# Query features of the later pairs transposed in 32x32 blocks on VectorE and moved by DMA

### What is the reference?

```python
def phi(x):                                  # x scaled by D ** -0.25
    h = x @ omega.T - sum(x * x, -1) / 2     # 128 features from 64 dims
    return exp(h - max(h, -1)) / sqrt(128)

q_p, k_p = phi(q), phi(k)                    # (4, 8, 576, 128)
kv, z = k_p.T @ v, sum(k_p, tokens)
x = (q_p @ kv) / (q_p @ z + 1e-6)            # to (2304, 512)
h = x @ w_in;  x = (h * clip(h + 3, 0, 6) / 6) @ w_out
h = x @ w_in2; x = (h * sigmoid(1.702 * h)) @ w_out2      # d_ff 2048
```

### Which lines change?

For the eleven later pairs the query features (a 128x1152 tile, nine groups of 128 columns) are transposed by VectorE in blocks of 32x32 into `q_blocks`; sixteen DMAs (twelve issued by SyncE, four by ScalarE) then put each block of 32 partitions into its place in the tile's memory; ScalarE casts the high part from there, VectorE subtracts for the low part. The TensorE transposes of these pairs go, the tails' too. The host rotates the second head's tokens, so that the tail group lies between the two heads.

```diff
-UNITS = (("q", "tail"), (), ("k",), ("turn0",), ("turn1",), ("kv",), ("nd0",), ("nd1",))
+UNITS = (("q", "tail"), ("cross",), ("k",), (), (), ("parts0", "kv", "parts1"), ("nd0",), ("nd1",))
...
+        def block_move(i, j):
+            to = phi_a[KQ][j * 32:(j + 1) * 32, :].rearrange("p (g c) -> p g c", g=GROUPS)
+            blocks = q_blocks[i * 32:(i + 1) * 32, :].rearrange("p (g c) -> p g c", g=GROUPS)
+            return to[:, :, i * 32:(i + 1) * 32], blocks[:, :, j * 32:(j + 1) * 32]
...  # SyncE
+            def moves(a):
+                sp.wait_ge(crossed, 2 * (a - LEAD) + 2)
+                for i in range(4):
+                    for j in range(4):
+                        if j != i:
+                            sp.dma_start(*block_move(i, j)).then_inc(moved[i], 16)
...
+                if a is not None and LEAD <= a:
+                    moves(a)
...  # TensorE
-                elif a >= LEAD:
-                    pe.wait_ge(exp_done, banks_to(a, "tail", 0) if h == 0 else banks_to(a, "k", 0))
...
-                nc.tensor.transpose(bank[:, 0:P], tile_of(a, KQ, 0, ST), ident[:])
+                if a < LEAD:
+                    nc.tensor.transpose(bank[:, 0:P], tile_of(a, KQ, 0, ST), ident[:])
...
-                elif what in ("turn0", "turn1"):
-                    turn(a, int(what == "turn1"))
...  # ScalarE
+            def moves(a):
+                act.wait_ge(crossed, 2 * (a - LEAD) + 2)
+                for i in range(4):
+                    nc.scalar.dma_start(*block_move(i, i)).then_inc(moved[i], 16)
+
+            def high_features(a, h):
+                for i in range(4):
+                    act.wait_ge(moved[i], 64 * (a - LEAD + 1))
+                nc.scalar.activation(q_hi[:, h, :], phi_a[KQ][:, h * S:(h + 1) * S], ACT.Copy).then_inc(turned_out, 1)
...
                 for a, what in now:
-                    if what in ("nd0", "nd1"):
+                    if what in ("nd0", "nd1", "parts0"):
                         attend(a, what)
...  # VectorE
+            def cross(a):
+                split_at = ST * FEAT
+                dve.wait_ge(exp_done, banks_to(a, "q", 0))
+                nc.vector.transpose(q_blocks[:, 0:split_at], phi_a[KQ][:, 0:split_at]).then_inc(crossed, 1)
+                dve.wait_ge(exp_done, banks_to(a, "tail", 0))
+                nc.vector.transpose(q_blocks[:, split_at:2 * S], phi_a[KQ][:, split_at:2 * S]).then_inc(crossed, 1)
+
+            def low_features(a, h):
+                dve.wait_ge(turned_out, 2 * a + h + 1)
+                nc.vector.tensor_tensor(q_lo[:, h, :], phi_a[KQ][:, h * S:(h + 1) * S], q_hi[:, h, :].bitcast(F32),
+                                        ALU.subtract).then_inc(q_lo_ready, 1)
...
                 low(n)
+                for a, what in now:
+                    if what == "cross":
+                        attend(a, what)
...  # host
+        y[LEAD:, 1] = np.roll(y[LEAD:, 1], full * P - S, axis=1)
```

More of the change, by code:

```diff
@@ L85, in build @@
         state_lo = sb("state_lo", [P, 4, D], F32R)
-        q_lo = sb("q_lo", [P, 2, S], F32R)
+        blocks_base = nc.sbuf_base
+        q_blocks = sb("q_blocks", [P, 2 * S])
         half_norm = sb("half_norm", [P, 2, 2, GROUPS])
         row_max, h_max, bias = (sb(name, [P, 2, GROUPS]) for name in ("row_max", "h_max", "bias"))
-        q_hi = nc.alloc_sbuf_tensor_at("q_hi", [P, 2, S], F32R, offset=(phi_base + 31) // 32 * 32)
+        q_lo = nc.alloc_sbuf_tensor_at("q_lo", [P, 2, S], F32R, offset=(phi_base + 31) // 32 * 32)
+        q_hi = nc.alloc_sbuf_tensor_at("q_hi", [P, 2, S], F32R, offset=(blocks_base + 31) // 32 * 32)
         at = (lo_base + 31) // 32 * 32 + (J // 2) * 512 * 4
@@ L124, in build @@
         turned_out = sem("turned_out")
+        crossed = sem("crossed")
+        moved = [sem(f"moved{i}") for i in range(4)]
         q_lo_ready = sem("q_lo_ready")
@@ L268, in tile_of @@
         def tile_of(a, kind, h, t):
+            if kind == KQ and a >= LEAD:
+                g = ST if t == ST else h * (ST + 1) + t
+                return phi_of(a, KQ)[:, g * FEAT:(g + 1) * FEAT]
             if t == ST:
@@ L599, in numerator @@
                     pe.wait_ge(turned_out, 2 * a + 2)
-                    if a == LEAD - 1:
+                if a == LEAD - 1:
+                    if half == 0:
                         pe.wait_ge(gated, 2)
-                else:
-                    pe.wait_ge(tails_out, a + 1)
-                    if a == LEAD - 1:
+                    else:
+                        pe.wait_ge(tails_out, a + 1)
                         pe.wait_ge(x_written, 2 * a)
@@ L620, in attend @@
                     projection(a, what)
-                elif what in ("turn0", "turn1"):
-                    turn(a, int(what == "turn1"))
                 elif what == "kv":
                     key_values(a)
-                else:
+                elif what in ("nd0", "nd1"):
                     numerator(a, int(what == "nd1"))
@@ L783, in attend @@
                     exps_of(a, what)
-                elif what in ("turn0", "turn1"):
-                    turned_head(a, int(what == "turn1"))
+                elif what == "cross":
+                    moves(a)
+                elif what in ("parts0", "parts1"):
+                    high_features(a, int(what == "parts1"))
                 elif what in ("nd0", "nd1"):
@@ L904, in _ @@
                 for a, what in now:
-                    if what not in ("nd0", "nd1"):
+                    if what not in ("nd0", "nd1", "parts0"):
                         attend(a, what)
@@ L969, in keep @@
                     return
-                den, num = sums[:, :, D:D + 1].to_broadcast([P, 2, D]), sums[:, :, 0:D]
-                tails, q = bank[:, 0:P].rearrange("p (h s) -> p h s", h=2), q_hi[:, :, ST * P:S]
+                den, num, made = sums[:, :, D:D + 1].to_broadcast([P, 2, D]), sums[:, :, 0:D], highs_to(a - 1)
                 nc.vector.tensor_copy(state_hi[:, 1:3, :], den).then_inc(high_set, 1)
                 nc.vector.tensor_copy(state_hi[:, 0:4:3, :], num).then_inc(high_set, 1)
-                nc.vector.tensor_copy(q, tails).then_inc(high_set, 1)
@@ L975, in keep @@
-                dve.wait_ge(high_set, 3 * (a - LEAD + 1) + 1)
+                dve.wait_ge(high_set, made + 1)
                 nc.vector.tensor_tensor(state_lo[:, 1:3, :], den, state_hi[:, 1:3, :].bitcast(F32), ALU.subtract)
-                dve.wait_ge(high_set, 3 * (a - LEAD + 1) + 2)
+                dve.wait_ge(high_set, made + 2)
                 nc.vector.tensor_tensor(state_lo[:, 0:4:3, :], num, state_hi[:, 0:4:3, :].bitcast(F32), ALU.subtract).then_inc(state_ready, 1)
-                dve.wait_ge(high_set, 3 * (a - LEAD + 1) + 3)
@@ L980, in keep @@
-                nc.vector.tensor_tensor(q_lo[:, :, ST * P:S], tails, q.bitcast(F32), ALU.subtract).then_inc(tails_out, 1)
+                if a < LEAD:
+                    tails, q = bank[:, 0:P].rearrange("p (h s) -> p h s", h=2), q_hi[:, :, ST * P:S]
+                    nc.vector.tensor_copy(q, tails).then_inc(high_set, 1)
+                    dve.wait_ge(high_set, made + 3)
+                    nc.vector.tensor_tensor(q_lo[:, :, ST * P:S], tails, q.bitcast(F32), ALU.subtract).then_inc(tails_out, 1)
@@ new lines, in highs_to @@
+            def highs_to(a):
+                return 2 * (a - LEAD + 2) + 1 if a >= LEAD - 1 else 0
+            def cross(a):
[4 more added lines that the diff above has]
+                nc.vector.transpose(q_blocks[:, split_at:2 * S], phi_a[KQ][:, split_at:2 * S]).then_inc(crossed, 1)
@@ L1054, in attend @@
                         take_tails(a - 1)
-                elif what in ("turn0", "turn1"):
-                    turned_low(a, int(what == "turn1"))
+                elif what == "cross":
+                    cross(a)
+                elif what in ("parts0", "parts1"):
+                    low_features(a, int(what == "parts1"))
             def split(c, blocks_k=range(KC), part=None):
@@ L1143, in _ @@
                         normalise(a, 0)
-                    elif what in ("kv", "turn0", "turn1"):
+                    elif what == "kv":
                         attend(a, what)
@@ L1157, in _ @@
                         normalise(a, 0)
-                    else:
+                    elif what != "cross":
                         attend(a, what)
                 low(n)
+                for a, what in now:
+                    if what == "cross":
+                        attend(a, what)
                 if n == 0:
@@ L1187, with in_order @@
     pairs, full = B * H // 2, S // P
+    def in_order(x):
+        y = x.reshape(pairs, 2, S, Dh).copy()
+        y[LEAD:, 1] = np.roll(y[LEAD:, 1], full * P - S, axis=1)
+        return y
     def cols(x):
-        return np.ascontiguousarray(x.transpose(0, 1, 3, 2).reshape(pairs, 2 * Dh, S))
+        return np.ascontiguousarray(in_order(x).transpose(0, 1, 3, 2).reshape(pairs, 2 * Dh, S))
     def tiles(x):
-        y = x.reshape(pairs, 2, S, Dh)
```

(1 more changed line is left out.)

### Where does the old version spend its time?

The page is one execution under the profiler, slowest core; times in us unless marked ns, Lnnn a source line. Parts: engine busy times, 40 slices in busy tenths (PEclk is TensorE's granted clock), DMA queues, the critical chain, the costliest instruction groups (busy, mean ns, idle before and its releaser), DMA issues.

```text
span 930.4 us, 13097 instructions
## 1 busy us (share of the span) xinstructions
PE 923.9 (99%) x5130; PEld 785.9 (84%) x5130; DVE 419.3 (45%) x801; ACT 378.8 (41%) x869; POOL 170.6 (18%) x182
## 2 busy tenths in 40 slices
PE   8999999999999999999999999999999999999998
PEld 8988888888888888888889988888888888888898
DVE  6966667655656566532233532242224222422322
ACT  6856565445445454432235732232223222322322
POOL 1765654212122110000007820000000000000000
PEclk9999999999999999999999999999999999999999
DMA  8644341221212210000004600010001000100000
GB/s 273 188 118 132 98 133 27 64 64 39 55 36 64 55 35 14 13 33 1 1 1 137 181 1 1 1 46 1 1 0 46 1 1 0 46 1 1 16 31 24
DMA packets 44254, 46.01 MB, mean 49 GB/s; under 512 B 25120, under 2 KB 25760, under 8 KB 44192
## 3 DMA queue, kind: packets, MB, share of 16 engines
q1 hardware_dynamic: 43680, 44.42, 16.3%
q10 hardware_dynamic: 512, 0.75, 0.3%
HBM read 40.44 MB, written 4.72 MB: 49 GB/s over the span
## 4 chain that ended last, share of the span: by engine, by line
PE 96%; DVE 1%; POOL 1%; DMA 1%; ACT 1%; issue 0%; ACTq 0%; DVEq 0%; POOLq 0%
PE acc L682 14%; PE acc L684 14%; PE acc L683 14%; PE hid L656 11%; PE hid L632 10%; PE hid L657 10%; PE att L657 4%; PE att L656 4%; PE att L632 4%; PE att L569 3%; PE att L531 3%; PE att L553 1%; PE acc L531 1%; PE att L517 1%; PE att L614 1%; PE att L616 1%
## 5 line engine op out<-in xcount | busy, mean ns | idle before, releaser
L682 PE MATMUL acc<-g_hi,w_out_hi 128*128 128x512 f32 (+1 forms) x640 | 237.7, 371 | 0.1
L684 PE MATMUL acc<-g_hi,w_out_lo 128*128 128x512 f32 (+1 forms) x640 | 235.9, 369 | 0.0
L683 PE MATMUL acc<-g_lo,w_out_hi 128*128 128x512 f32 (+1 forms) x640 | 235.6, 368 | 0.0
L656 PE MATMUL hid<-x_hi,w_in_hi 128*128 128x512 f32 (+1 forms) x476 | 179.2, 376 | 0.9 <-DVE R L1071 0.8
L657 PE MATMUL hid<-x_hi,w_in_lo 128*128 128x512 f32 (+1 forms) x476 | 175.2, 368 | 0.0
L632 PE MATMUL hid<-x_lo,w_in_hi 128*128 128x512 f32 (+1 forms) x476 | 175.2, 369 | 0.0
L1078 DVE TENSOR_TENSOR g_lo<-R,g_hi 128x512 fp32r<-128x512 f32 (+1 forms) x160 | 107.9, 674 | 82.8 <-ACT g_hi L828 82.6
L684 PEld LDWEIGHTS acc<-g_hi,w_out_lo 128*128 128x128 f32 x640 | 120.6, 188 | 20.4
L682 PEld LDWEIGHTS acc<-g_hi,w_out_hi 128*128 128x128 f32 x640 | 120.8, 189 | 19.4 <-issue 0.5
L683 PEld LDWEIGHTS acc<-g_lo,w_out_hi 128*128 128x128 f32 x640 | 120.8, 189 | 18.9
L828 ACT ACTIVATE g_hi<-R 128x512 fp32r<-128x512 f32 (+1 forms) x160 | 94.8, 592 | 84.6 <-DVE R L1073 52.6
(11 more groups left out here) (165 smaller groups left out, 1096.8 us busy)
## 6 DMA issues: line engine op xcount, KB each, us to landing
X<-w_in SPq DMA_DIRECT2D x16, 256.0 KB, 2.6
X<-w_out SPq DMA_DIRECT2D x16, 256.0 KB, 2.9
out_t<-X SPq DMA_DIRECT2D x16, 256.0 KB, 2.2
rows<-q_n SPq DMA_DIRECT2D x13, 288.0 KB, 3.2
rows<-k_n SPq DMA_DIRECT2D x13, 288.0 KB, 3.0
v_rows<-v_n SPq DMA_DIRECT2D x14, 256.0 KB, 3.3
q_cols<-q_t SPq DMA_DIRECT2D x11, 256.0 KB, 2.5
k_cols<-k_t SPq DMA_DIRECT2D x11, 256.0 KB, 2.7
```

Of the source, the lines that this page charges most:

```text
L656: nc.tensor.matmul(bank, w_hi[0][:, at], x_hi[:, k, x0:x0 + t], start=(k == 0), stop=False)
L682: nc.tensor.matmul(bank, w_hi[1][:, at], g_hi[:, g, 0:t], start=(s == 0), stop=False)
L683: nc.tensor.matmul(bank, w_hi[1][:, at], g_lo[:, g, 0:t], start=False, stop=False)
L684: last = nc.tensor.matmul(bank, w_lo[1][:, at], g_hi[:, g, 0:t], start=False, stop=(s == J - 1))
```

### What were the times without the change?

| | |
|---|---|
| time, median of 3 | 931.57 us (930.76 to 931.58) |
| the profiled execution | 932.24 us, span 930.4 us |
| TensorE matmul busy | 923.9 us (99%) |
| VectorE, ScalarE, GpSimd busy | 419.3, 378.8, 170.6 us |
| TensorE's share of the chain that ended last | 96% |
| granted TensorE clock | 9 in every slice (full) |

### Did it help?

Change in run time: +2.4%.

953.93 us median (949.76 to 956.05, 4 runs) against 931.58 us for the kernel before on the same chip (930.76 to 932.11): ratio 1.0235, 95% interval 1.0198 to 1.0272. The profiled execution has a span of 951.2 us where the kernel before had 930.4, so 20.8 us are to be explained.

What follows compares the result with a forecast made beforehand. The prediction took TensorE to bound the kernel, busy 923.9 of 930.4 us. Removed transposes save 10.9 us, of which 4 us are given back to new waits: 924.5 us, range 919 to 938.

Steps and rivals of the forecast that it cites:

- What TensorE saves, 0.99 us a pair, 10.9 us: On TensorE, eleven later pairs each lose two groups of four transposes (0.45 us a group) and a single one (about 0.09).
- The prices of the new work: VectorE's block transposes 1.5 us a pair; DMA issues about 0.6 us each, SyncE's twelve 7.2 us; landing about 2.5 us.
- the gate's chain loses 0 to 0.4 us in a later pair and about 1 us in the first four or five: Before TensorE's next hidden block: block transposes and ScalarE's issues cost these waits, given 2.0 us of slack, 0.9 lost.
- in the same stretch: ScalarE's four DMA issues, about 0.6 us each, sit among key exps, gate and gating product before the next hidden block.
- SyncE's moves start when the block transposes end: On SyncE: block transposes to landed blocks takes some 10 us, and the numerators follow about 12 to 13 us after.
- 0.3 us a pair: On TensorE: the two casts and two subtractions left may hold it this long in each pair.
- 4 us given back: Total allowed for new waits of TensorE, taken off the 10.9 us its removed transposes save.
- The case for slower, 953 us: Small SBUF-to-SBUF pieces land some 3 us later; ScalarE and numerators wait: 2 us net a pair, at worst; slower 0.22.
- 28 ns as the most: On the DMA queues: the most a packet takes, so a pair's 4,608 pieces take 5 to 8 us.

### Why was the prediction wrong?

The forecast was a gain of 7 us, to 924.5; the kernel took 953.9 us, 22 us more than before. The main cause is where the new work stands in the engines' orders. On ScalarE a wait for VectorE's block transposes (1.3 us) and four DMA issues (2.6 us) stand ahead of the weight casts, the key exponentials and the gate that TensorE's next hidden block needs. With these issues moved one iteration later the kernel took 938.0 us, 16 us less.

- **What TensorE saves, 0.99 us a pair, 10.9 us: right.** With the transposes gone and nothing put in their place the kernel took 922.0 us instead of 931.3, and TensorE's busy time fell by 11.0 us. Reading a small matmul's cost from start to next start, and counting the slower first matmul behind it, was sound.
- **The prices of the new work: right, within a fifth.** VectorE's two block transposes took 0.70 and 0.80 us, 1.50 us together (1.5 forecast). An issue took 0.61 us on SyncE and 0.63 on ScalarE (0.6), but the twelve of a pair took 7.9 to 8.9 us (7.2). A move landed 2.0 us after its issue (2.5).
- **That the gate's chain loses 0 to 0.4 us in a later pair and about 1 us in the first four or five: the first failed step.** The prediction named the transposes and ScalarE's issues as "in the same stretch" and priced the stretch from one pair that had 2.0 us of slack. It left out that ScalarE waits for the transposes before it issues: in the first later pair it computed nothing for 4.1 us, and the key exponentials began at 77.5 us, where their bias was there at 75.5. With the issues later they began at 75.95. And the slack differs from pair to pair: at the chunk's end at 168 us the product was done 0.05 us before the block that needs it. The waits were 11.3 us, in six pairs: 1.2 to 3.1 us in each of the first four, where 1 us was forecast, and the longest, 3.1 us, at two chunk ends. Without any moves 6.0 us were left, and without block transposes as well 1.9 us; with ScalarE's four moves put back they rose to 12.6 us.
- **That SyncE's moves start when the block transposes end: the second failed step.** SyncE works in order, and in the first two later pairs its moves stood behind loads of weights. Those waited for GpSimd, and GpSimd for ScalarE's casts, which stood behind ScalarE's issues. The moves started at 80.6 us instead of 73.6; the numerators of two pairs waited 4.6 and 4.5 us, and all numerators 9.4 us, where 0.3 us a pair had been allowed. With the moves ahead of the weight loads they started at 73.3 us, those two waits went, and the kernel took 943.5 us.
- **The clock: a term that was missing.** The waits add up to 20.7 us. Behind the four longest of them, 3.1 to 4.6 us, TensorE ran at 0.50, the 1.2 GHz level, for 20.2 us of its work, which is another 10.1 us.
- **The sum: 4 us given back.** As written, the terms for the gate (1 us in four or five pairs, 0 to 0.4 in the others) and the numerators (0.3 us a pair) add up to 7.3 to 10.7 us. Even so the forecast would have been no loss, 928 to 931 us; TensorE's idle time rose by 19.9 us and the clock took 10.1.
- **The case for slower, 953 us: the right size by luck, on a partly different way.** It was told as small pieces that land 3 us late. The blocks did land late and ScalarE did wait for them in order, up to 6.4 us, but each move landed 2.0 us after its issue: what was late was the issue. And over half of the waiting was for the gate, which that sentence had not, nor the clock. Its chance, 0.22, was tied to the transfers alone.

The ladder of medians (the kernel before took 931.3 to 931.8 us beside them): nothing in place of the transposes 922.0; with block transposes on VectorE 928.4; with ScalarE's four moves 939.0; with SyncE's twelve too, which is the change, 953.9. The last step is large because SyncE's moves were late in two pairs: the numerators' waits rose from 0 to 9.4 us, and the loss to the clock from 4.9 to 10.1 us.

The Trainium skill, page "DMA: Bandwidth & Descriptors", section "Issuing engines are not separate DMA queues", says that starting DMAs from several engines saves only the sequencer's time to initiate them, which is usually small relative to the DMA. No run here tests the first half, since none issues all sixteen moves from one engine. The second is not so in this trace: one issue was 0.61 to 0.63 us against 2.0 us to landing. And where it is spent matters: the four moves on ScalarE, with its wait for the transposes ahead of them, cost 10.5 us of the kernel's time in the run that had only them.

### What carries over to other kernels?

A DMA issue is work of the engine that issues it and stands in its program order: before moving work off the bottleneck, put every new operation, every new issue and the wait ahead of it into the order of its engine, see what stands behind it, and measure the slack of that chain at its worst place (the end of a chunk) and not at a typical one. A queue that waits in order for a slot is no place for a transfer that is urgent. Where TensorE is the bottleneck, count on a slow clock behind long waits: here 20.7 us of waits brought 10.1 us more. The two are not in proportion. In the changed kernel a slow stretch followed each wait of 3.1 us and more and none of 1.7 us and less. But with the moves on SyncE earlier a wait of 2.7 us had none behind it, and with ScalarE's issues later one of 2.0 us had one.

### What did the runs show of the hardware?

- Small pieces were cheap. The change adds 53,504 packets, nearly all of 128 bytes from SBUF to SBUF. From the page's shares, the two DMA queues' packet time on the 16 engines rose from 16.6% of 930.4 us to 20.8% of 951.2 us, by 694 us of engine time in all, so 13 ns a packet, where the prediction had 28 ns as the most; a move of 288 pieces landed in 2.0 us (1.9 to 3.3).
- At 0.50 of the clock the numerator's matmuls of 288 columns follow each other at 0.24 us, at full clock at 0.13:

```profile
93.20 0.44 PE L642 MATMUL att<-q_hi,state_hi 128*128 128x288 f32 x1
93.44 0.44 PE L643 MATMUL att<-q_hi,state_lo 128*128 128x288 f32 x1
93.68 0.44 PE L644 MATMUL att<-q_lo,state_hi 128*128 128x288 f32 x1
```

- VectorE's 32x32 block transposes of float32 ran at the pace of its other operations: 128x512 in 0.70 us and 128x640 in 0.80, where its 128x512 subtraction takes 0.69.
